# Expert feed-forward and gated product in one block, with rows in expert order

### What does this kernel compute?

```python
# x: (3072, 320), 8 experts, hidden size 1024
logits = x @ w_gate
e_idx = np.argmax(logits, axis=1)
gate_w = probs[np.arange(N), e_idx]              # softmax of logits
eom = 1.0 / (1.0 + np.exp(-(x @ w_output_gate)))
for e in range(E):
    mask = e_idx == e
    h = np.maximum(x[mask] @ w1[e], 0.0)
    out[mask] = gate_w[mask, None] * eom[mask, e, None] * (h @ w2[e])
# second network, hidden size 1536
gate = 1.0 / (1.0 + np.exp(-(out @ w_gate2)))
val = out @ w_val
return gate * val @ w_out
```

### What was edited?

The two functions become one block, `feed_forward`, in which the gated product follows the experts with semaphores only. The result rows of the experts are stored without the padding between experts, each tile at row `row_out`, so that a later tile overwrites what a tile before it left behind its expert's rows; a store waits for the one before it. The gated product takes rows in that order, with plain loads; a table (`token_table`, written by GpSimd with indirect DMAs, read back in order) holds each row's token and scale, and GpSimd scatters the output rows to their tokens. Expert rows and results have three buffers instead of two, and the load of tile t + 5 is issued ahead of the store of tile t. The scales are computed in the first three expert tiles. The first gated tile's transposes and weight split go into the last expert tile. Two blocks end without GpSimd's drain.

```diff
 # attention: tables of the tiles
+num = keep.num
+step(nc.vector.tensor_tensor(ctmp[:], cmp_[:], num[0:1, 0:E - 1]... , ALU.mult))
+step(nc.vector.tensor_reduce(startf[:], ctmp[:], AX.X, ALU.add))
 ...
+step(nc.vector.tensor_tensor(startf[:], startf[:], before[:], ALU.add))
+step(nc.vector.tensor_scalar(startf[:], startf[:], -float(NT), None, ALU.add))
+step(nc.vector.tensor_tensor(startf[:], startf[:], real[:], ALU.mult))
+step(nc.vector.tensor_scalar(startf[:], startf[:], float(NT), None, ALU.add))
+nc.vector.tensor_copy(keep.row_out[:], startf[:].rearrange("p t o -> p (t o)"))
 ...
-        block = stack.enter_context(nc.Block())
+        block = stack.enter_context(nc.Block(no_gpsimd_drain=True))
 # feed_forward, GpSimd, behind the last weights
+            def sorted_tokens():
+                nc.gpsimd.iota(pay[:].bitcast(I32)[:, :, 0]...).then_inc(pay_ready, 1)
+                pool.wait_ge(pay_ready, 2)
+                for u in range(NU):
+                    pool.indirect_dma_start(out=tab_d, out_offset=bass.IndirectOffsetOnAxis(ap=keep.pos[:, u:u + 1], axis=0),
+                                            in_=pay[:, u, :], in_offset=None).then_inc(tab_out, 16)
+                pool.wait_ge(tab_out, 16 * NU)
+                pool.dma_start(order[:], tab_d.rearrange("(u p) w -> p u w", p=P)).then_inc(tab_in, 16)
+            def scaled_rows(T):
+                for b in range(B):
+                    pool.wait_ge(yg_in[b], T * 16 + 16)
+                    nc.gpsimd.tensor_tensor(yg[b][:], yg[b][:], order[:, T * B + b, 1:2].to_broadcast([P, DX]), ALU.mult).then_inc(yg_scaled, 1)
+            def scattered_rows(T):
+                for b in range(B):
+                    pool.wait_ge(o_copied[b // 2], T * 2 + (b % 2 + 3))
+                    pool.indirect_dma_start(out=out_d, out_offset=bass.IndirectOffsetOnAxis(ap=order[:].bitcast(I32)[:, T * B + b, 0:1], axis=0),
+                                            in_=ob[b], in_offset=None).then_inc(stored[b], 16)
+            sorted_tokens()
+            pool.wait_ge(tab_in, 16)
+            for T in range(3):
+                scaled_rows(T)
+            for T in range(NTILE):
+                scattered_rows(T)
+                if T + 3 < NTILE:
+                    scaled_rows(T + 3)
 # feed_forward, SyncE
-            def store(t, j):
+            def store(t, j, before):
+                row = sp.value_load(keep.row_out[0:1, bass.ds(t, 1)], min_val=0, max_val=NT)
                 sp.wait_ge(y_kept, t + 1)
                 sp.wait_ge(y_done, t + 2)
-                sp.dma_start(ys_d[bass.ds(t * P, P), :], y[j][:]).then_inc(y_out[j], 16)
+                sp.wait_ge(y_out[(j + 2) % 3], before * 16 + 16)
+                sp.dma_start(ys_d[bass.ds(row, P), :], y[j][:]).then_inc(y_out[j], 16)
+            for t in range(5):
+                load(t, t % 3)
+            with sp.Fori(0, (MT - 5) // 3) as i:
+                load(i * 3 + 5, 2)
+                store(i * 3, 0, i)
...
+            tokens(0)
+            for t in range(MT - 5, MT):
+                store(t, t % 3, (t + 2) // 3)
+            for T in range(1, NTILE):
+                sp.wait_ge(gxt_done, KB * T)
+                tokens(T)
 # feed_forward, VectorE: the scales in the first three expert tiles
+                if isinstance(t, int) and t < 3:
+                    (places, chosen, scales)[t]()
 # feed_forward, ScalarE, behind the expert tiles
+            high_parts(0)
+            result(LAST, LAST % 3, LAST // 3)
+            out_high(0)
+            for j in range(3):
+                act.wait_ge(y_out[j], 16 * ((MT + 2 - j) // 3) + 16)
+            tile(0)
 # feed_forward, TensorE
+                if isinstance(t, int) and t == LAST:
+                    for k in range(KB):
+                        gx_transposes(0, k)
+                else:
+                    x_transposes(t + 1, (j + 1) % 3, i)
                 layer2(t - 1, at_before)
...
+            h_transposes(LAST)
+            layer2(LAST, final)
+            pe.wait_ge(y_done, LAST + 2)
             tile(0)
...
+            outputs(NTILE - 1, GB - 1, final=True)   # signals behind each 128 tokens
```

More of the change, by code:

```diff
@@ L930, in gated_raw, with feed_forward @@
             r1[:, 2 * n:2 * n + (F2 // P - O_FIRST) * DM].rearrange("p (k n) -> p k n", n=DM))
-def experts(nc, keep, xs_d, ys_d, w1_d, w2_d, wgv_d, wo_d):
+def feed_forward(nc, keep, xs_d, ys_d, tab_d, w1_d, w2_d, wgv_d, wo_d, out_d):
     FB = FE
     HW = F1 // 2
+    GB = F2 // P
+    TW = B * P
+    NTILE = NC
+    KB = KF + 1
+    GW = 2
+    NGRP = GB // GW
+    N2 = 2 * F2
+    LAST = MT - 1
     with ExitStack() as stack:
@@ L959, in experts @@
-        p_y = m.ps("ep_y", [P, DM])
+        past = yg[3][:, 0:NU * (E - 1)].rearrange("p (u e) -> p u e", e=E - 1)
+        shifted = yg[2][:, 0:NU * E].rearrange("p (u e) -> p u e", e=E)
+        one = yg[1][:, 0:NU * E].rearrange("p (u e) -> p u e", e=E)
+        gh = wt[:, 0:KB * N2].rearrange("p (k n) -> p k n", n=N2)
+        at = 2 * WSLOT
+        gxh, gxl = (wt[:, at + n * 2 * KB * TW:at + (n + 1) * 2 * KB * TW].rearrange("p (u k t) -> p u k t", u=2, t=TW)
+                    for n in range(2))
@@ new lines, in feed_forward @@
+        at += 4 * KB * TW
+        low_size = KF * 2 * GW * P
+        low_at = [at + g * low_size for g in range(4)] + [KB * N2, WSLOT]
+        gl = [wt[:, n:n + low_size].rearrange("p (k a n) -> p k a n", k=KF, a=2) for n in low_at]
+        at = WSLOT + low_size
+        oh, ol = (wt[:, at + n * GB * DM:at + (n + 1) * GB * DM].rearrange("p (k n) -> p k n", n=DM) for n in range(2))
+        g0, g1, grem, o0, o1 = gated_raw(keep)
+        graw = [g0, g1]
+        gt = [h[:, j * TW:(j + 1) * TW] for j in range(2)]
@@ new lines, in feed_forward @@
+        ghh = [hh[:, j * B:(j + 1) * B, :].rearrange("p f t -> p (f t)") for j in range(2)]
+        ghl = [hl[:, j * B:(j + 1) * B, :].rearrange("p f t -> p (f t)") for j in range(2)]
+        ob = [y[0][:, 0:DM], y[1][:, 0:DM], xin[0][:, 0:DM], xin[1][:, 0:DM]]
+        bank = [m.ps(f"bank{n}", [P, TW]) for n in range(8)]
+        p_h = [bank[2], bank[3]]
+        p_th = [bank[n][:].rearrange("p (f t) -> p f t", t=P) for n in (4, 5)]
+        p_x = bank[6][:, 0:DX].rearrange("p (k t) -> p k t", t=P)
@@ L961, in experts @@
+        p_y = bank[7][:, 0:DM]
+        p_gx = bank[0]
+        p_g = [bank[1], bank[2]]
+        p_v = bank[3]
+        p_o = [bank[n][:, 0:DM] for n in (4, 5, 6, 7)]
         ident_ready = m.sem("ident_ready")
-        xin_in = [m.sem(f"xin_in{j}") for j in range(2)]
-        y_out = [m.sem(f"y_out{j}") for j in range(2)]
+        xin_in = [m.sem(f"xin_in{j}") for j in range(3)]
+        y_out = [m.sem(f"y_out{j}") for j in range(3)]
         xt_done = m.sem("ext_done")
@@ L978, in experts @@
         y_kept = m.sem("y_kept")
+        pay_ready = m.sem("pay_ready")
+        tab_out = m.sem("tab_out")
+        tab_in = m.sem("tab_in")
+        rem_copied = m.sem("rem_copied")
+        high_done = m.sem("high_done")
+        low_done = m.sem("low_done")
+        out_low = m.sem("out_low")
+        yg_in = [m.sem(f"yg_in{b}") for b in range(B)]
+        yg_scaled = m.sem("yg_scaled")
+        gxt_done = m.sem("gxt_done")
+        gxh_done = m.sem("gxh_done")
+        gxl_done = m.sem("gxl_done")
+        gate_done = m.sem("gate_done")
+        val_done = m.sem("val_done")
+        sig_done = m.sem("sig_done")
+        gt_done = m.sem("gt_done")
+        ghh_done = m.sem("ghh_done")
+        ghl_done = m.sem("ghl_done")
+        o_done = m.sem("o_done")
+        o_last = m.sem("o_last")
+        o_copied = [m.sem(f"o_copied{i}") for i in range(2)]
+        stored = [m.sem(f"stored{b}") for b in range(B)]
         ticks = m.sem("eticks")
@@ L983, in lone, with group, x_bank, out_rows @@
             eng.sem_inc(ticks, 1)
-        block = stack.enter_context(nc.Block())
+        def group(w, g):
+            return w.rearrange("p (a n) -> p a n", a=2)[:, :, g * GW * P:(g + 1) * GW * P]
+        def x_bank(T, k):
+            return (p_gx, bank[1], bank[6])[k] if isinstance(T, int) and T == 0 else p_gx
+        def out_rows(g):
+            f = g * GW
+            raw = o0[:, f:f + GW, :] if f < O_FIRST else o1[:, f - O_FIRST:f - O_FIRST + GW, :]
+            return raw, oh[:, f:f + GW, :], ol[:, f:f + GW, :]
+        block = stack.enter_context(nc.Block(no_gpsimd_drain=True))
         @block.gpsimd
@@ L1083, in step @@
                 nc.scalar.activation(h[:, 0:HW], p_h[0][:], ACT.Relu).then_inc(relu_a, 1)
-                x_high(t + 1)
-                if not isinstance(t, int):
-                    result(t - 1, 1 - j, i)
+                if isinstance(t, int) and t == LAST:
+                    for k in range(KB):
+                        gx_high(0, k, 0)
+                else:
+                    x_high(t + 1)
+                if isinstance(t, int) and t == 2:
+                    act.wait_ge(shifted_ready, 2)
```

(193 more changed lines are left out.)

399 lines of the change are left out of this document (104 added, 295 removed).

### What did one profiled run look like?

How to read it: one execution, slowest core, us unless ns; L and a number is a source line. 1 busy time by engine, 2 the same in 40 slices (tenths; PEclk the granted TensorE clock), 3 DMA queues, 4 the chain that set the end, 5 groups by cost and what they waited for, 6 DMA issues and landing times. The chain is left out here.

```text
span 920.6 us, 16418 instructions
## 1 busy us (share of the span) xinstructions
PE 845.7 (92%) x4941; PEld 746.3 (81%) x4942; DVE 403.3 (44%) x773; ACT 281.9 (31%) x592; POOL 268.4 (29%) x274
## 2 busy tenths in 40 slices
PE   0999999954999999998996799999999999999997
PEld 0898888853889888897986588888888888888886
DVE  8488888884222323223234655333323323322322
ACT  2534444431233222322232343222222222222221
POOL 8234345533655576652000503003003003000000
PEclk9999999985999999999999799999999999999999
DMA  6445579518798878869210201001001001000000
GB/s 250 129 130 151 154 230 268 158 61 280 219 289 223 227 228 243 253 166 288 88 51 28 68 0 35 30 1 35 28 0 35 28 0 34 28 0 0 29 1 29
DMA packets 55170, 103.48 MB, mean 112 GB/s; under 512 B 5920, under 2 KB 41120, under 8 KB 54368
## 3 DMA queue, kind: packets, MB, share of 16 engines
q0 software_dynamic: 20080, 57.55, 21.5%
q1 hardware_dynamic: 30960, 38.01, 12.9%
q10 hardware_dynamic: 4096, 7.51, 2.7%
HBM read 86.53 MB, written 16.32 MB: 112 GB/s over the span
## 5 line engine op out<-in xcount | busy, mean ns | idle before, releaser
L1455 PE MATMUL p_g<-wt 128*128 (+1 forms) x576 | 144.8, 393 | 2.3 <-issue 2.3
L1455 PE MATMUL p_v<-wt 128*128 (+1 forms) x576 | 143.7, 392 | 0.0
L1417 DVE TENSOR_TENSOR gh<-p_v,sg 128x512 f32<-128x512 f32 x72 | 49.7, 691 | 208.1 <-PE p_v L1455 199.9
L1455 PEld LDWEIGHTS p_v<-wt 128*128 128x128 f32 x576 | 108.8, 189 | 23.1 <-DVE gh L1417 0.4
L1455 PEld LDWEIGHTS p_g<-wt 128*128 128x128 f32 x576 | 105.5, 188 | 21.5 <-issue 2.7
L127 POOL TENSOR_TENSOR wt<-raw,wt 128x2048 f32 (+2 forms) x21 | 88.6, 4229 | 62.2 <-DMA wt<-in_w 45.2
L1177 PE MATMUL ep_h<-wt,exh 128*128 x310 | 96.8, 410 | 4.9 <-POOL wt L127 3.1
L1467 PE MATMUL p_o<-wt,ghh 128*128 128x320 f32 x288 | 90.4, 314 | 0.5 <-DVE ghl L1419 0.5
L1363 ACT CAST ghh<-gh 128x512 fp32r<-128x512 f32 x72 | 44.6, 619 | 146.9 <-DVE gh L1417 146.9
L1311 POOL DMA_INDIRECT yg<-ys_sorted,keep_pos x24 | 23.9, 995 | 224.8 <-PE gp_x L1444 217.9
L1113 DVE TENSOR_TENSOR ehl<-ep_th,ehh 128x512 fp32r<-128x512 f32 x62 | 40.0, 686 | 112.7 <-ACT ehh L1089 112.7
(11 more groups left out here) (226 smaller groups left out, 1454.1 us busy)
## 6 DMA issues: line engine op xcount, KB each, us to landing
wt<-in_w POOLq DMA_DIRECT2D x8, 1280.0 KB, 9.9
raw<-in_w POOLq DMA_DIRECT2D x7, 1280.0 KB, 15.0
wt<-in_w POOLq DMA_DIRECT2D x8, 1024.0 KB, 5.9
raw<-in_w POOLq DMA_DIRECT2D x7, 1024.0 KB, 12.2
kv<-in_kv ACTq DMA_DIRECT2D x20, 320.0 KB, 3.3
xin<-xs_sorted SPq DMA_DIRECT2D x32, 192.0 KB, 3.8
ys_sorted<-ey SPq DMA_DIRECT2D x31, 192.0 KB, 1.9
ktk<-in_k SPq DMA_DIRECT2D x24, 180.0 KB
```

The lines of the kernel that those rows point to most:

```text
L1417: nc.vector.tensor_tensor(h[f % 2][:], p_v[:], sg[f % 2][:], ALU.mult).then_inc(h_done, 1)
L1455: last = nc.tensor.matmul(bank[:], w, x.rearrange("p u t -> p (u t)"), start=(i == 0), stop=(i == len(pairs) - 1))
```

### What were the times without the change?

| | |
|---|---|
| median of 3 runs | 925.12 us (922.65 to 925.93) |
| profiled execution | 922.23 us, its span 920.6 us |
| TensorE matmul busy | 845.7 us, 92% of the span |
| VectorE, ScalarE, GpSimd busy | 403.3, 281.9, 268.4 us |
| recurrence, experts, gated (by the first and last matmuls) | to about 202 us; 218 to 500 us; 510 to 916 us |
| granted TensorE clock, mean | 0.975 |
| DMA | 103.48 MB, mean 112 GB/s |

### What did the forecast say?

TensorE was taken as the bound, busy almost without a break, so only its gaps could be won. 14 + 2.4 - 1.8 - 3 = 11.6 us took 925.1 to 913.5 us, range 909 to 918.5.

### Faster or slower?

The edit saved 1.7% of the run time.

| | before | after |
|---|---|---|
| median, first comparison | 923.88 us (920.4 to 925.93, 4 runs) | 907.17 us (906.37 to 911.86, 4 runs) |
| median, second comparison, on the chip of the first four experiments | 925.66 us (922.65 to 930.43, 13 runs) | 912.49 us (907.24 to 916.19, 4 runs) |
| profiled execution, its span | 922.23 us, 920.6 us | 907.56 us, 906.0 us |
| TensorE matmul busy | 845.7 us | 838.1 us |

The ratio of after to before is 0.9831 (95% interval 0.9805 to 0.9858) in the first comparison and 0.9859 (0.9819 to 0.9899) in the second. The kernel became faster by 1.4 to 1.7%.

A forecast was written before the change was run, and what follows sets the result against it.

The forecast's parts named there:

- Border: Between last expert matmul and first gated product: 15.7 us gap, 1.7 slow start, less 2.0 and 1.5; about 14 us back.
- Rest of the gated product: Gated product after its first steps: TensorE busy almost without a break, so no gain was entered.
- End: At the kernel's end: four indirect stores, issued singly by GpSimd at 0.97 plus 0.30 us, replace four plain; 3 us charged.
- Tables ahead of the experts: Before the experts: six more small table operations, two near 0.39 us each, add about 1.8 us to that path.
- Expert rows: In the expert tiles: a third row buffer and loads ahead of stores remove short waits for rows, 2.4 us.
- The way to the slower side: Last expert tile: GpSimd's table chain late, TensorE waits some 20 us and loses its clock, about 932 us; slower: chance 0.04.

The follow-up runs named there:

- the first four experiments: Changed kernel unedited, 912.49 us; against it, gated preparation behind the last store, 921.27; last scales step one tile earlier, 912.15; one operand of the scales' multiplication in PSUM, 910.45.

### Why was the prediction right in direction and too small?

The direction and the place were right: the change is faster because the idle time of TensorE between the experts and the gated product is gone. Of 15.7 us behind the last expert matmul 0.73 us were left. With the first gated tile's loads, transposes and splits put back behind the last expert store, and all else of the change kept, that stretch was 13.66 us again, the granted clock fell to 0.50 there, and the span grew from 905.4 to 919.3 us, 13.9 us where the traces of before and after lie 14.6 us apart. By the medians it was 8.8 us (912.49 to 921.27) of 13.2.

The sum was the step that failed, with 11.6 us against 14.6 us in the traces, and the time it was taken off. The miss is spread over several terms. Its largest piece, 1.4 us in the rest of the gated product, was put at nothing, and the term of the expert rows came out right only because two errors cancelled. Term by term:

- **Border, forecast 13.9 us, measured 14.5.** It was taken as 17.4 us of idle and half-clock time, less 2.0 for the first tile's twelve transposes, less 1.5 for the copy of the last result and the split behind it. The idle time fell by 14.98 us. The first two steps of the gated product became only 0.49 us shorter, since a wait of 1.04 us for VectorE came with them. The transposes were charged too high: all twelve take 1.47 us inside the last expert tile, and the three of a next expert tile, 0.49 us, are not needed there, so they cost 0.98. The copy left 0.73 us.
- **Rest of the gated product, not in the sum, measured 1.4.** From the first output product to the end of the last matmul it took 390.65 us before and 389.28 after. This is not the border's doing, since with the preparation put back behind the last store it took 389.26 us. What else in the change did it, no run shows.
- **End, forecast 3 us, measured 2.1.** That four indirect stores go out one by one was right, 1.27 us apart. The prediction did not count that the last step now signals each 128 tokens by themselves, so the first store is issued at 899.18 us, before the last matmul ends at 899.22.
- **Tables ahead of the experts, forecast 1.8 us, measured 1.6.** Their operations took what was said, but the next block begins sooner after the last of them: 0.36 us instead of 1.13, from the end of VectorE's work to GpSimd's first instruction. The block now ends without GpSimd's drain; no run shows that this alone did it.
- **Expert rows, forecast 2.4 us, measured 1.4, or 2.4 without the moved transposes: the right number for a wrong reason.** The last fourteen tiles gained 4.4 us. The wait that went, 2.2 us near 437 us, had also lowered the granted clock behind it, to 0.83 from 435 to 445 us. What removed it was not the third buffer: with loads only two ahead no wait came, and with stores in front of loads again, in one execution, one of 3.9 us did. The first seventeen tiles lost 3.0 us, which the prediction had not seen. A 128x24 multiplication of VectorE, moved there with the scales, stood still for 7.23 us until GpSimd had ended a subtraction, and TensorE waited 3.9 us. The Trainium skill's page "SBUF — State Buffer", section "Who interferes with whom", states that a VectorE instruction with two inputs in SBUF contends with a GpSimd instruction that reads SBUF, and that the loser stands still for the whole of it. The trace agrees in the two ends, 253.43 and 253.38 us, though it has the VectorE instruction begin first, at 246.20 us, and the subtraction at 247.71. With one of the two inputs in PSUM it took 0.18 us. Two inputs are not the whole of it: with loads two ahead it was an addition with one input in SBUF that stood still, for 7.68 us, and TensorE waited 4.6 us. Without the stall this stretch became only about 1 us shorter, no more than single traces differ there, and TensorE waited 5.9 us for weights instead of 3.2. So the stretch may hang on the weights that GpSimd loads and splits as well; how the 3.0 us divide between the two is not settled.

Another 2.9 us of the miss lie in the subtraction itself. Durations of one execution, 922.23 us, were taken off the median of three, 925.12 us; from 922.23 us the 14.6 us of the traces lead to 907.6, the profiled execution after. Eight executions of the changed kernel ran from 906.4 to 916.2 us, so the first median, 907.17, was on the low side of what it does, and the range of 909 to 918.5 us was too high by 1.8 us for it and held the second median, 912.49 us. The way to the slower side, a token table that is late, did not occur: the first gated transposes ran at 488.97 us without a wait.

### What carries over to other kernels?

A barrier between two stages costs more than the time of the barrier: all that the next stage needs first (gather, scaling, transposes, splits of weights) stands in the open behind it, 15.7 us here, and TensorE's granted clock had fallen to 0.50 by the time it started again; look for work of the next stage that can go into the last tile of this one, and check which buffers are free by then. In a queue that issues in order, put a load that is only waiting for its buffer ahead of a store that waits for a result; that did here what a deeper prefetch was thought to do. When small vector work is moved beside a long GpSimd operation, see what GpSimd does at that moment and which operands come from SBUF, and price a new wait only after looking whether another resource, here perhaps the weights, was going to stop the engine there anyway.

### What did the runs show of the hardware?

- Four executions of the changed kernel on one chip ran from 907.24 to 916.19 us. Two of the six experiments' traces show where about 5 us of such a difference can come from: TensorE's matmuls run at about half their rate until about 43 us instead of 34 to 37 us, in code that the edits do not touch. The same six matmuls of the recurrence take 1.42 us there and 0.80 at the full rate; busy time and the granted clock's column (1.00) look alike, and only the number of matmuls in 36 to 42 us, 27 against 47, tells the two apart. First the execution with the scale's operand in PSUM, then the changed kernel on the same chip:

```profile
36.00:42.00 6.00, 6.00 (x27) 5.49 (x27) 1.92 (x4) 0.83 (x2) 0.92 (x2) 1.00 0.54 166
```

```profile
36.00:42.00 6.00, 6.00 (x47) 5.38 (x46) 4.90 (x12) 2.31 (x6) 1.88 (x3) 1.00 0.52 168
```

  The first expert transposes begin at 224.2 us in the one and at 219.2 us in the other. The Trainium skill's page "TensorE: Matmul & The Clock Gate", section "Part 1: The HAM clock gate (the "warmup" mystery)", says that how many matmuls run slowly at the start varies from run to run of one kernel. The two traces fit that, and here it makes half a per cent. Why these matmuls were slow with a granted clock of 1.00 the traces do not show.
- VectorE's multiplication was recorded as begun at 246.20 us, 1.5 us before GpSimd's subtraction began, while GpSimd was issuing loads, and did not end before the subtraction did. In that phase too it stood still with two operands in SBUF, and not with one in PSUM. With loads two ahead the addition with one input in SBUF did the same: it was recorded as begun at 244.70 us, the subtraction at 246.64, and they ended together at 252.4 us.
